# Router logits with the weights stationary in four column groups, then transposed and summed

**Profiler page.** The page is one execution under the profiler, slowest core; times in us unless marked ns, Lnnn a source line. Parts: engine busy times, 40 slices in busy tenths (PEclk is TensorE's granted clock), DMA queues, the critical chain, the costliest instruction groups (busy, mean ns, idle before and its releaser), DMA issues.

```text
span 837.5 us, 11359 instructions
## 1 busy us (share of the span) xinstructions
PE 760.3 (91%) x4401; PEld 684.3 (82%) x4401; DVE 487.2 (58%) x709; ACT 222.8 (27%) x407; POOL 185.4 (22%) x175
## 2 busy tenths in 40 slices
PE   2689899999999999999999999999199999999996
PEld 2478788888898897889899989998188889898895
DVE  5487774797559855785558645764443543534412
ACT  3342322222222123122222122222132332423210
POOL 3355531043102410242013311221200010200202
PEclk9999999999999999999999999999589999999999
DMA  9627781011201210000000001320243070260101
GB/s 359 254 105 264 265 294 33 1 48 57 70 1 33 71 70 1 1 27 31 21 1 13 27 1 51 99 93 1 97 137 123 13 273 30 63 252 0 58 1 56
DMA packets 23676, 71.03 MB, mean 85 GB/s; under 512 B 2384, under 2 KB 2384, under 8 KB 23120
## 3 DMA queue, kind: packets, MB, share of 16 engines
q1 hardware_dynamic: 20720, 60.84, 20.5%
q0 software_dynamic: 2912, 9.59, 3.1%
HBM read 46.38 MB, written 24.04 MB: 84 GB/s over the span
## 4 chain that ended last, share of the span: by engine, by line
PE 70%; DVE 18%; issue 6%; ACT 3%; DMA 2%; POOL 1%; SPq 0%; DVEq 0%; POOLq 0%; ACTq 0%
PE gate_ps L860 7%; PE gate_ps L862 6%; PE val_ps L860 6%; PE gate_ps L861 6%; PE val_ps L861 6%; PE val_ps L862 6%; DVE act_buf L745 5%; PE acc_ps L944 4%; PE acc_ps L946 4%; PE acc_ps L945 4%; PE acc_ps L1034 3%; PE acc_ps L1033 3%; PE acc_ps L1035 3%; DVE act_buf L743 2%; PE side_ps L921 2%
## 5 line engine op out<-in xcount | busy, mean ns | idle before, releaser
L745 DVE RECIPROCAL act_buf<-act_buf 128x384 f32<-128x384 f32 x72 | 183.8, 2553 | 2.5
L437 POOL TENSOR_TENSOR h_lo<-act_buf,h_hi 128x384 fp32r<-128x384 f32 x72 | 72.8, 1011 | 390.7 <-ACT h_hi L543 390.7
L543 ACT ACTIVATE h_hi<-act_buf 128x384 fp32r<-128x384 f32 x72 | 37.7, 524 | 262.7 <-DVE act_buf L755 258.4
L743 DVE TENSOR_SCALAR act_buf<-act_buf 128x384 f32<-128x384 f32 x72 | 39.8, 552 | 110.9 <-ACT act_buf L532 110.8
L860 PE MATMUL val_ps<-x_hi,wv_hi 128*128 128x384 f32 x288 | 99.1, 344 | 2.0 <-DVE act_buf L755 2.0
L860 PE MATMUL gate_ps<-x_hi,wg_hi 128*128 128x384 f32 x288 | 100.6, 349 | 0.0
L861 PE MATMUL gate_ps<-x_lo,wg_hi 128*128 128x384 f32 x288 | 97.7, 339 | 0.0
L862 PE MATMUL gate_ps<-x_hi,wg_lo 128*128 128x384 f32 x288 | 97.6, 339 | 0.0
L861 PE MATMUL val_ps<-x_lo,wv_hi 128*128 128x384 f32 x288 | 97.2, 337 | 0.0
L862 PE MATMUL val_ps<-x_hi,wv_lo 128*128 128x384 f32 x288 | 97.1, 337 | 0.0
L944 PE MATMUL acc_ps<-wo_hi,h_hi 128*128 128x512 f32 x216 | 89.3, 413 | 0.3 <-POOL h_lo L437 0.3
(11 more groups left out here) (194 smaller groups left out, 1464.0 us busy)
## 6 DMA issues: line engine op xcount, KB each, us to landing
w_raw<-in_moe_w SPq DMA_DIRECT2D x32, 512.0 KB, 9.3
dispatched<-row_buf SPq DMA_DIRECT2D x4, 2376.0 KB, 12.9
q_buf<-in_q SPq DMA_DIRECT2D x6, 768.0 KB, 4.4
out_rows<-row_buf SPq DMA_DIRECT2D x2, 2304.0 KB, 12.0
v_buf<-in_v SPq DMA_DIRECT2D x14, 325.0 KB, 4.7
k_buf<-in_k SPq DMA_DIRECT2D x14, 320.0 KB, 3.1
xr_buf<-dispatched SPq DMA_DIRECT2D x4, 1056.0 KB, 5.3
wg_lo_stage<-in_moe_w_gate SPq DMA_DIRECT2D x6, 512.0 KB, 8.0
```

The lines of the kernel that those rows point to most:

```text
L437: pool.tensor_tensor(h_lo[:, f % 2, :], act_buf[:, f % 2, :], h_hi[:, f % 2, :].bitcast(F32), ALU.subtract).then_inc(h_lo_set, 1)
L543: act.activation(h_hi[:, f % 2, :], act_buf[:, f % 2, :], ACT.Copy).then_inc(h_hi_set, 1)
L743: dve.tensor_scalar(buf, buf, 1.0, None, ALU.add).then_inc(gate_step, 1)
L745: dve.reciprocal(buf, buf).then_inc(gate_step, 1)
```

**Starting point.**

- time, median of 3 (lowest to highest): 839.73 us (839.56 to 839.80)
- profiled execution: its own time / its span: 839.68 us / 837.5 us
- TensorE matmul (PE) busy: 760.3 us, 91%
- VectorE (DVE) busy: 487.2 us, 58%
- ScalarE (ACT) / GpSimd (POOL) busy: 222.8 us, 27% / 185.4 us, 22%
- mean granted TensorE clock: 0.981 of full speed
- stretch 584 to 607 us (last rows, route, scatter, load): PE busy 4.58 us, granted clock 0.58

**Task.**

```python
def _moe_ref(x, w_gate, w_val, w_out):            # 2304 x 512, 1536 hidden
    gate = 1.0 / (1.0 + np.exp(-(x @ w_gate)))
    return (gate * (x @ w_val) @ w_out).astype(np.float32)

def _moe2_ref(x, w_gate, w1, w2, capacity):       # E = 8 experts
    logits = x @ w_gate                           # 2304 x 512 by 512 x 8
    expert_idx = np.argmax(logits, axis=1)
    probs = np.exp(logits - logits.max(-1, keepdims=True))
    probs /= probs.sum(-1, keepdims=True) + 1e-09
    gate_w = probs[np.arange(N), expert_idx]
    # each row goes into the next free slot of its expert, in row order
    h = np.maximum(np.einsum('ecd,edf->ecf', disp, w1), 0.0)
    y = np.einsum('ecf,efd->ecd', h, w2)
    # out[i] = gate_w[i] * y[expert, slot] for the rows that found a slot
```

**Change tried.** Before, each block's turned rows were the stationary operand (128 x 128, four times per block, one for each quarter of the contraction), the router's weights the moving one (8 columns), and the four results were added in PSUM. After, the router's weights, padded with zeros to 32 columns, are stationary, each quarter in its own group of 32 columns of the array and so in its own 32 partitions of PSUM, and the turned rows move through (128 columns). The four quarters are not added there: for each tile ScalarE copies the 128 x 384 result to SBUF, a new job M turns it by three transposes, and VectorE adds the four quarters while it takes the logits out of PSUM. M stands at place 10 of the table, Z moves from 10 to 12, R from 11 to 13, S from 14, 17, 20 to 15, 18, 21.

```diff
@@ -40,6 +40,7 @@
     HALF = SLOTS // 2
     PIECES2 = FC2 // 2
     ROUTE = 16
+    RG = P // KC
     FAR = 2 * E * SLOTS
     assert NT * T == N and 2 * DH == P and D == 4 * P and capacity <= SLOTS and TAIL == DH and FC2 == 8
     LAST = NT - 1
@@ -66,7 +67,8 @@
         row_buf = sb("row_buf", [P, NB, XW])
         x2_T = sb("x2_T", [P, 2, KC * P])
         ident = sb("ident", [P, P])
-        wr_sb = sb("wr_sb", [P, KC, E])
+        wr_sb = sb("wr_sb", [P, KC, RG])
+        parts_T = sb("parts_T", [P, T])
         before = sb("before", [P, P], BF16)
         ones = sb("ones", [P, P], BF16)
         k_part = sb("k_part", [P, 2, P])
@@ -165,6 +167,7 @@
         h_hi_set, h_lo_set, out_summed = (sem(x) for x in ("h_hi_set", "h_lo_set", "out_summed"))
         row_copied, row_turned, x2_set = (sem(x) for x in ("row_copied", "row_turned", "x2_set"))
         logits_summed, logits_read, logits_exped = (sem(x) for x in ("logits_summed", "logits_read", "logits_exped"))
+        parts_copied, logits_turned = (sem(x) for x in ("parts_copied", "logits_turned"))
         ranks_summed, ranks_read, route_step, routed = (sem(x) for x in ("ranks_summed", "ranks_read", "route_step", "routed"))
         scattered = [sem(f"scattered{j}") for j in range(NB)]
         first_known, list_step, list_ready = (sem(x) for x in ("first_known", "list_step", "list_ready"))
@@ -193,7 +196,8 @@
         EARLY = 5
 
         ROWS = {1: [("O", 0), ("O", 1), ("O", 2)], 3: [("T", 0)], 4: [("T", 1)], 5: [("L", 0)], 6: [("T", 2)],
-                7: [("L", 1)], 8: [("L", 2)], 10: [("Z",)], 11: [("R",)], 14: [("S", 0)], 17: [("S", 1)], 20: [("S", 2)]}
+                7: [("L", 1)], 8: [("L", 2)], 10: [("M",)], 12: [("Z",)], 13: [("R",)], 15: [("S", 0)], 18: [("S", 1)],
+                21: [("S", 2)]}
         QUERY = {9: [("qm",)], 11: [("qs", 0)], 12: [("qs", 1)], 13: [("qs", 2)], 16: [("Q",)], 17: [("qn", 0)],
                  18: [("qn", 1)], 19: [("qn", 2)], 23: [("D", 0)], 25: [("D", 1)], 27: [("D", 2)], 29: [("D", 3)]}
         PAIR = {0: "kp", 2: "A", 4: "B", 5: "K", 7: "C"}
@@ -211,7 +215,7 @@
             return jobs
 
         LAST_ROWS = [("O", LAST, 0), ("O", LAST, 1), ("O", LAST, 2), ("T", LAST, 0), ("T", LAST, 1), ("L", LAST, 0),
-                     ("T", LAST, 2), ("L", LAST, 1), ("L", LAST, 2), ("Z", LAST), ("R", LAST), ("S", LAST, 0),
+                     ("T", LAST, 2), ("L", LAST, 1), ("L", LAST, 2), ("M", LAST), ("Z", LAST), ("R", LAST), ("S", LAST, 0),
                      ("S", LAST, 1), ("S", LAST, 2)]
 
 
@@ -509,6 +513,11 @@
                     if n >= 2:
                         act.wait_ge(logits_summed, n - 1)
                     act.activation(x2_T[:, n % 2, :], side_ps[0][:, :], ACT.Copy).then_inc(x2_set, 1)
+                if kind == "L" and more[0] == NB - 1:
+                    act.wait_ge(logits_summed, NB * t + NB)
+                    if t:
+                        act.wait_ge(logits_turned, t)
+                    act.activation(parts_T[:, :], side_ps[2][:, 0:T], ACT.Copy).then_inc(parts_copied, 1)
                 if kind == "Z":
                     act.wait_ge(route_step, ROUTE * t + 3)
                     act.activation(shifted[:, :, :], shifted[:, :, :], ACT.Exp).then_inc(logits_exped, 1)
@@ -548,11 +557,11 @@
                 if t < LAST:
                     for c in range(KC):
                         job("X", t + 1, c)
-            for one in LAST_ROWS[:9]:
+            for one in LAST_ROWS[:10]:
                 job(*one)
             act.wait_ge(val_summed, FC * NT)
             high(0, "w2", 0)
-            for one in LAST_ROWS[9:]:
+            for one in LAST_ROWS[10:]:
                 job(*one)
             for j in range(1, PIECES2 - 1):
                 high(0, "w2", j)
@@ -711,10 +720,10 @@
                     dve.wait_ge(x_hi_set, KC * t + c + 1)
                     dve.tensor_tensor(x_lo[:, c, :], side_ps[c % 2][:, 0:T], x_hi[:, c, :].bitcast(F32),
                                       ALU.subtract).then_inc(x_lo_set, 1)
-                if kind == "L" and more[0] == NB - 1:
-                    dve.wait_ge(logits_summed, NB * t + NB)
-                    dve.tensor_copy(logit[:, :, :], side_ps[2][:, 0:NB * E].rearrange("p (g e) -> p g e", g=NB)
-                                    ).then_inc(logits_read, 1)
+                if kind == "M":
+                    dve.wait_ge(logits_turned, t + 1)
+                    quarters = side_ps[0][:, 0:T].rearrange("p (g c e) -> p g e c", g=NB, c=KC)[:, :, 0:E, :]
+                    dve.tensor_reduce(logit[:, :, :], quarters, AX_X, ALU.add).then_inc(logits_read, 1)
                     dve.wait_ge(logits_read, t + 1)
                     choose(t)
                 if kind == "R":
@@ -915,12 +924,18 @@
                 if kind == "L":
                     j, = more
                     if j == 0:
-                        take(side_ps[2], logits_read, t + 1)
+                        take(side_ps[2], parts_copied, t + 1)
                     pe.wait_ge(x2_set, NB * t + j + 1)
                     for c in range(KC):
-                        mm = pe.matmul(side_ps[2][:, E * j:E * (j + 1)], x2_T[:, (NB * t + j) % 2, P * c:P * (c + 1)],
-                                       wr_sb[:, c, :], start=c == 0, stop=c == KC - 1)
+                        mm = pe.matmul(side_ps[2][RG * c:RG * (c + 1), P * j:P * (j + 1)], wr_sb[:, c, :],
+                                       x2_T[:, (NB * t + j) % 2, P * c:P * (c + 1)], start=True, stop=True)
                     mm.then_inc(logits_summed, 1)
+                if kind == "M":
+                    take(side_ps[0], logits_read, t + 1)
+                    pe.wait_ge(parts_copied, t + 1)
+                    for j in range(NB):
+                        mm = pe.transpose(side_ps[0][:, P * j:P * (j + 1)], parts_T[:, P * j:P * (j + 1)], ident[:, :])
+                    mm.then_inc(logits_turned, 1)
                 if kind == "R":
                     take(side_ps[1], ranks_read, t + 1)
                     pe.wait_ge(route_step, ROUTE * t + 5)
@@ -1101,7 +1116,8 @@
     for name in ("moe_w_gate", "moe_w_val"):
         laid[name] = inputs[name].reshape(kc, P, -1, P).transpose(1, 2, 0, 3)
     laid["moe_w_out"] = inputs["moe_w_out"].reshape(-1, P, d).transpose(1, 0, 2)
-    laid["moe2_w_gate"] = inputs["moe2_w_gate"].reshape(kc, P, e).transpose(1, 0, 2)
+    laid["moe2_w_gate"] = _np.zeros((P, kc, P // kc), inputs["moe2_w_gate"].dtype)
+    laid["moe2_w_gate"][:, :, :e] = inputs["moe2_w_gate"].reshape(kc, P, e).transpose(1, 0, 2)
     laid["moe2_w1"] = inputs["moe2_w1"].reshape(e, kc, P, -1, P).transpose(0, 2, 3, 1, 4)
     laid["moe2_w2"] = inputs["moe2_w2"].reshape(e, -1, P, d).transpose(0, 2, 1, 3)
```

**Effect.** Change in run time: +2.0%.

| | before | changed |
|---|---|---|
| time, median | 839.76 us (839.56 to 840.98) | 858.37 us (856.74 to 859.32) |
| ratio, 95% interval | 1 | 1.0205 (1.0181 to 1.0228) |
| profiled execution: its time / its span | 839.68 / 837.5 us | 859.32 / 857.5 us |
| PE busy / DVE busy | 760.3 / 487.2 us | 764.2 / 475.1 us |
| mean granted TensorE clock, profiled execution | 0.981 | 0.968 |

The kernel became 18.6 us slower. TensorE's busy time grew by 4 us of 760 only; the rest is waiting, and part of the busy time was spent at half clock: the granted clock was 0.50 on the mean from 178.4 to 184.7 us, 0.51 from 276.8 to 280.3 and 0.51 from 373.9 to 379.3, each behind a wait of 5.9 us.

The account below looks back on a forecast made before the run. TensorE was taken as the limit, with the last tile's rows a bare chain through TensorE, ScalarE and VectorE. Terms -2.7 + 2.0 + 1.5 - 0.8 made about 0; possible full overlap put the centre slightly lower: 838.2 us, range 833.5 to 844.5.

Parts of the forecast that it names:

- the term for the ranks: Ranks moved behind the attention job: 1.8 us wait for VectorE's score removed, about 1 us back for readers; -0.8 us.
- a job fall from 0.9 to 0.75 us: Logit job on TensorE, six tiles: neighbouring quarters' records overlap, five record times; saves 18 x 0.15 = 2.7 us.
- 0.2 us to change over: Logit job on TensorE: changeover added to five record times of 0.55 us, giving 0.75 us.
- some 5 us more: Logit jobs: full overlap of the four quarters, near 0.35 us a job, gives this further gain.
- The rival that feared no overlap at all: Logit jobs: column groups do not overlap, job 1.05 us, time 845 us; no own chance, slower by over 0.2%: 0.32.
- the turns of the partial sums: New transposes on TensorE: about 0.4 us in each of five tiles, +2.0 us.
- The copy and the turns at the end of the last tile: Last tile, between products and VectorE: copy (0.48 us), handovers, three transposes at lowered clock; +1.5 us.

**Why the prediction was wrong.**

The prediction was 838.2 us, in a range of 833.5 to 844.5 us; the kernel took 858.4 us.

**The main cause.** The change moved the job that finds the ranks of a tile's rows two places down the table that every engine follows in order. On TensorE the ranks now stand behind an attention product that is written to the same PSUM bank, and so wait until VectorE has read it; the value product of the same step (step 4 of the 12 steps of a tile) waits behind them. That is 5.9 us in each of three tiles, 17.7 us, and TensorE's clock was at half after each (0.50, 0.51 and 0.51 granted). In the kernel before, the waits at that attention product came to 4.5 us. Moving the ranks and the scatters alone, with the old logits in everything, gave 857.94 us, a ratio of 1.0196 (1.0175 to 1.0217) to the kernel before, with 14.8 us of this wait in three tiles.

**The step that failed** was the term for the ranks: it counted 1.8 us of waits taken away and "about 1 us back" for the wait on the readers of the attention product. The wait was seen and its sign was right, its size was not: 17.7 us. The readers were priced without VectorE's order. The trace of the kernel before would have shown it: in step 4 VectorE starts a reciprocal of 2.55 us at 173.80, the readers of the attention product stand behind it, begin at 176.27 and end at 177.21; TensorE is done with the output product, and so at the ranks' new place, at 172.5 us. That is a wait of 4.7 us, against 5.1 us measured with the ranks and scatters moved alone. In the changed kernel the readers ended no later, 35.9 us behind the first copy of that tile's rows against 36.4 before, but TensorE was there after 30.1 us in place of 31.6, with quicker logits and without the old wait for the score: 5.9 us of wait.

**A second limit stood behind the bank.** With the ranks in a bank that was free, all else as changed, the kernel took 852.0 us: the wait went from 17.7 us at the ranks to 11.6 us at the next job that needs VectorE, the maxima of the keys. Here VectorE's order is what costs. It used to find the ranks right behind step 3's multiplication, while ScalarE's exponential was under way. Moved, that stretch stays idle (3.73 us), and the ranks stand ahead of step 4's multiplication and of the keys' maxima, which began 39.2 us behind the first copy in place of 36.9. Putting VectorE's part back into its stretch, with TensorE's part in the free bank one place earlier and the exponential one place earlier, brought the changed kernel to 842.3 us.

**The clock made it dearer.** Behind the three waits the matrix products ran at half clock for 6.3, 3.5 and 5.4 us: in the first tile PE idled from 172.5 to 178.4, and records of 384 columns then came 0.32 us apart until 184.7, where they come 0.17 apart at full clock (1.00 granted). By these distances the three stretches lost some 2.8, 1.6 and 2.4 us. The prediction had no such term. The granted clock in this trace goes with the distances: 0.50 on the mean from 178.4 to 184.7 us, behind the idle stretch, and 1.00 from there to 187.0 us; it was 0.51 in the other two stretches and 1.00 in the 1.5 us behind each.

**The sum nearly closes.** Taken from a tile's first copy of its rows to the next tile's, tiles 1 to 3 grew by 5.84, 4.72 and 5.41 us. The terms are 5.9 us of wait and 2.8, 1.6 and 2.4 for the clock, less 1.5 for the waits of before that are gone and 0.8 for the logits: 6.4, 5.2 and 6.0, about half a microsecond too much in each. Tile 4 grew by 2.75 us, with a wait of 2.2 us of the value product on the multiplication, tile 5 fell by 0.78. The rest of the 20.0 us between the two profiled spans is 0.5 us behind the last tile's copy and 1.6 us ahead of the first copy, where no changed job has yet run; that stretch took between 137.9 and 142.4 us over all the profiles, so the 1.6 us lie within its scatter.

**The new logits: right in sign, too small in size.** The prediction had a job fall from 0.9 to 0.75 us, since it let only neighbouring records overlap and added 0.2 us to change over; no row shows that 0.2, which was its author's estimate. The job fell from 0.81 us to 0.36 us, 0.45 us saved in each of 18. The prediction added that a job of 0.35 us would give "some 5 us more"; from 0.75 to 0.35 us, 18 jobs give 7.2. With all four quarters in one group of columns and the same number of records a job took 0.99 us and the kernel 11.4 us more, so the saving comes from groups that run side by side, and not from narrow weights. The rival that feared no overlap at all was wrong, although its time (845 us) lay nearer to the outcome: that was luck. From 0.99 to 0.36 us is a factor of 2.75 for four groups. By itself the new form gave 0.78 us in a tile without waits: three jobs give 1.35 us, so about 0.57 us went to the turns of the partial sums, where 0.4 was predicted.

**The tail: the new work had its price, and quicker logits paid for most of it.** The copy and the turns at the end of the last tile were to add 1.5 us, and they took that, from 607.26 to 608.77. But the logits ahead of them were quicker, and the end of that tile grew by 0.4 us only (24.2 to 24.6 us).

**The gain that the new logits do bring was not cashed in.** In equal places they were 4.2 us faster (852.0 against 856.2 us, with single runs of each scattering by 4 us). With the ranks back in their stretch the ratio to the kernel before was still 1.0018 (0.9998 to 1.0037): three waits of 2.5 us on the keys' maxima remain. Whether the choice of the expert, now two places later, holds VectorE back for them was not tried; with the old logits its later place, together with the exponential's, cost some 0.8%.

**What to carry to other kernels.**

Before a job moves in a table that all engines follow in order, look in each engine's timeline at what stands ahead of it at its new place, and at what filled the gap that it leaves. Price a shared PSUM bank by the time at which its last reader can run in its own engine's order, not by that reader's duration. Freeing the bank may only show the next wait, so look for that too. When TensorE waits as long as here (5.9 us), add the stretch at half clock that follows (3.5 to 6.3 us). Treat the new arithmetic and the moved jobs as two changes, measured apart.

**What the runs showed of the hardware.**

- Eight fp32 records of 128 columns in four groups of 32 columns took 0.36 us from start to next start; the same records in one group took 0.99 us, 0.12 us a record.
- TensorE's clock stayed at half after work resumed, and not equally long each time. Behind the gap at the end of the last tile it was granted 0.50 for 4 us from the first turn (607.4) in the profile of before, and 0.99 on the mean over the next 11 us; in the profile with the ranks put back it was 0.50 for 12 us from where work resumed (610.2 to 622.2), and 1.00 from 622.5 us to 624. From the last tile's copy to the end these two took 255.5 and 258.3 us; the work differs only by the new logits' copy and turns, and the changed kernel, which has them too, took 256.0. Before, and with the ranks put back:

```profile
607.40:611.50 4.10, 4.09 (x20) 3.48 (x20) 1.72 (x3) 2.02 (x4) 0.00 (x0) 0.50 0.00 0
611.50:622.50 11.00, 9.51 (x62) 8.69 (x61) 5.88 (x14) 4.30 (x8) 0.18 (x1) 0.99 0.28 97
```

```profile
610.00:622.50 12.50, 10.78 (x47) 9.81 (x48) 3.56 (x6) 3.34 (x7) 0.00 (x0) 0.51 0.00 0
```

- Small VectorE operations on 128x3 values took 0.96, 0.96 and 0.97 us at 169.87, 170.87 and 171.86 us in the kernel before, while GpSimd worked through a tensor in SBUF (the row below), and 0.17, 0.16 and 0.16 us at 530.43, 530.64 and 530.83, the same three lines of the program with GpSimd idle from 530.4 us on. GpSimd's row in the first place:

```profile
169.76 3.05 POOL L394 TENSOR_TENSOR q_buf<-q_buf,q_stat 128x512 f32<-128x512 f32 x3
```
